# A woven attention unit in five TensorE pieces instead of three, and the scaling of r moved later on VectorE

## The diff under test

`second` is split into the first two coarse levels (`second`), the other two (`third`) and the products with the state (`fourth`); the pairs become `fifth`. One dense tile stands between any two pieces that follow each other. The number and kind of matmuls stay the same. The wait for `start_ready` stands ahead of the first coarse half. On VectorE the multiplication that scales r for the next unit moves from behind the placing of the coarse levels to behind the preparing of the next unit's pairs, which is ahead of that unit's coarse operands and of its carried state.

```diff
--- before.py
+++ after.py
@@ -543,8 +543,6 @@
                 n, _, k = unit_of(b, i)
                 for g in PLACED[:3]:
                     place(n, k, g, WOVEN)
-                if has_next(b, i):
-                    scale_r(*next_of(b, i))
 
         def place_pairs(b, i):
 
@@ -554,6 +552,7 @@
                     place(n, k, g, WOVEN)
                 if has_next(b, i):
                     prepare_pairs(*next_of(b, i))
+                    scale_r(*next_of(b, i))
 
         def prepare(b, i, levels=COARSE):
 
@@ -974,9 +973,15 @@
             pe.wait_ge(coarse_ready, n + 1)
             pe.wait_ge(placed, len(PLACED) * n + 3)
             pe.sem_inc(pe_held, 1)
-            for i, g in enumerate(COARSE):
-                last = level(g, LEVELS, i * HP * W // 2)
-            last.then_inc(coarse_done, 1)
+            coarse_levels(0)
+            coarse_levels(1)
+
+        def coarse_levels(half):
+
+            for i in range(2 * half, 2 * half + 2):
+                last = level(COARSE[i], LEVELS, i * HP * W // 2)
+            if half:
+                last.then_inc(coarse_done, 1)
 
         def pairs(n, k, home):
 
@@ -1073,14 +1078,26 @@
                 from_window(1 - k, 1).then_inc(y_done, 1)
 
         def second(b, i):
+
+            n, _, k = unit_of(b, i)
+            if not begun(b, i):
+                pe.wait_ge(start_ready, n + 2)
+                pe.wait_ge(coarse_ready, n + 1)
+                pe.wait_ge(placed, len(PLACED) * n + 3)
+                pe.sem_inc(pe_held, 1)
+                coarse_levels(0)
+
+        def third(b, i):
+            if not begun(b, i):
+                coarse_levels(1)
+
+        def fourth(b, i):
+            n, _, k = unit_of(b, i)
+            from_state(n, k)
+
+        def fifth(b, i):
             n, _, k = unit_of(b, i)
             pe.wait_ge(start_ready, n + 2)
-            if not begun(b, i):
-                coarse(n)
-            from_state(n, k)
-
-        def third(b, i):
-            n, _, k = unit_of(b, i)
             pairs(n, k, WOVEN)
 
         def v_tile(b, i):
@@ -1158,58 +1175,70 @@
         def batch(b):
             first(b, 0)
             v_tile(b, 0)
+            second(b, 0)
             v_tile(b, 1)
-            second(b, 0)
+            third(b, 0)
             v_tile(b, 2)
+            fourth(b, 0)
             before(b, 5)
             u_tile(b, 0)
-            third(b, 0)
+            fifth(b, 0)
             before(b, 6)
             v_tile(b, 3)
             first(b, 1)
             v_tile(b, 4)
+            second(b, 1)
             v_tile(b, 5)
-            second(b, 1)
+            third(b, 1)
             before(b, 7)
+            fourth(b, 1)
             u_tile(b, 1)
-            third(b, 1)
+            fifth(b, 1)
             s_part(b, 0, 0)
             s_part(b, 0, 1)
             u_tile(b, 2)
             first(b, 2)
             s_part(b, 1, 0)
+            second(b, 2)
             s_part(b, 1, 1)
-            second(b, 2)
+            third(b, 2)
             out_tile(b, 0)
+            fourth(b, 2)
             u_tile(b, 3)
-            third(b, 2)
+            fifth(b, 2)
             s_part(b, 2, 0)
             s_part(b, 2, 1)
             first(b, 3)
             out_tile(b, 1)
+            second(b, 3)
             u_tile(b, 4)
-            second(b, 3)
+            third(b, 3)
             s_part(b, 3, 0)
+            fourth(b, 3)
             s_part(b, 3, 1)
-            third(b, 3)
+            fifth(b, 3)
             out_tile(b, 2)
             u_tile(b, 5)
             first(b, 4)
             s_part(b, 4, 0)
+            second(b, 4)
             s_part(b, 4, 1)
-            second(b, 4)
+            third(b, 4)
             out_tile(b, 3)
+            fourth(b, 4)
             u_tile(b, 6)
-            third(b, 4)
+            fifth(b, 4)
             s_part(b, 5, 0)
             s_part(b, 5, 1)
             first(b, 5)
             out_tile(b, 4)
+            second(b, 5)
             u_tile(b, 7)
-            second(b, 5)
+            third(b, 5)
             s_part(b, 6, 0)
+            fourth(b, 5)
             s_part(b, 6, 1)
-            third(b, 5)
+            fifth(b, 5)
             s_part(b, 7, 0)
             s_part(b, 7, 1)
 
```

## What the kernel has to compute

```python
for t in range(S):                       # attention, per batch and head
    cur = einsum('bhd,bhe->bhde', u * k[t], v[t])
    y[t] = einsum('bhd,bhde->bhe', r[t], state + cur)
    state = w * state + einsum('bhd,bhe->bhde', k[t], v[t])

h = relu(x @ w_in); u, v = halves(h)     # first network, x is y of all heads
v = (v - mean(v)) / sqrt(var(v) + 1e-6)
x = (u * (w_spatial @ v + b_spatial)) @ w_out

h = relu(x @ w_in2)                      # second network
x = (h * sigmoid(conv3(h))) @ w_out2
```

## Where the time went without the edit

| What | before |
|---|---|
| median of three runs | 685.22 us (683.7 to 689.55) |
| the profiled execution's own time | 683.3 us |
| its span in the profile | 681.5 us |
| TensorE matmul busy (PE) | 635.9 us, 93% |
| TensorE weight load busy (PEld) | 601.2 us, 88% |
| VectorE busy (DVE) | 448.1 us, 66% |
| ScalarE busy (ACT) | 284.9 us, 42% |
| GpSimd busy (POOL) | 239.8 us, 35% |
| mean granted clock of TensorE | 0.945 |

### One profiled run, no edit

One profiled execution on the slowest core, in us unless ns is written; L12 is line 12 of the kernel. 1 busy time (PEld: TensorE's weight loads), 2 busy tenths in 40 slices (PEclk: granted clock), 3 DMA queues, 4 the chain that ended last, 5 costly groups with the idle time before them and its releaser, 6 DMA issues. The chain is left out here.

```text
span 681.5 us, 21972 instructions
## 1 busy us (share of the span) xinstructions
PE 635.9 (93%) x9456; PEld 601.2 (88%) x9456; DVE 448.1 (66%) x782; ACT 284.9 (42%) x619; POOL 239.8 (35%) x198
## 2 busy tenths in 40 slices
PE   4979888999899998998899899899999999999998
PEld 4979677998788897987899789798999999999997
DVE  6676588568758774767656734322787777777874
ACT  4254344222135121236212216433755755765664
POOL 3454424231116221225123102564345435433433
PEclk9585699999989998998989989999999999999999
DMA  7465521334311425231423200600504205200101
GB/s 242 141 189 170 141 66 40 89 104 137 101 29 39 162 71 165 66 101 40 135 58 109 84 19 30 253 2 1 140 1 128 80 1 134 75 1 1 71 0 70
DMA packets 34999, 59.44 MB, mean 87 GB/s; under 512 B 2912, under 2 KB 27616, under 8 KB 34912
## 3 DMA queue, kind: packets, MB, share of 16 engines
q1 hardware_dynamic: 30208, 51.11, 23.9%
q0 software_dynamic: 4704, 7.08, 4.1%
HBM read 41.66 MB, written 16.52 MB: 85 GB/s over the span
## 5 line engine op out<-in xcount | busy, mean ns | idle before, releaser
L1461 POOL TENSOR_TENSOR gated<-work,gated 128x383 fp32r<-128x383 f32 x64 | 77.2, 1225 | 117.9 <-ACT gated L1380 117.9
L64 PE MATMUL psum<-w,vn 128*128 128x384 f32 x576 | 110.4, 344 | 2.7 <-POOL vn L663 1.3
L64 PE MATMUL acc<-w,gated 128*128 128x384 f32 x576 | 106.1, 338 | 0.4 <-POOL gated L1461 0.4
L64 PEld LDWEIGHTS psum<-w,vn 128*128 128x128 f32 x576 | 100.3, 191 | 6.0 <-POOL vn L663 2.6
L64 PEld LDWEIGHTS acc<-w,gated 128*128 128x128 f32 x576 | 101.3, 188 | 0.8 <-POOL gated L1461 0.8
L967 PE MATMUL psum<-lev 48*64 48x32 f32 x3840 | 75.5, 232 | 15.9 <-issue 11.1
L967 PEld LDWEIGHTS psum<-lev 48*64 48x64 f32 x3840 | 70.1, 148 | 22.7 <-issue 22.6
L412 DVE COPY_PREDICATED blocks<-mask,psum 128x256 f32<-128x256 int32 x96 | 49.0, 510 | 52.9 <-ACT blocks L728 22.5
L728 ACT ACTIVATE gated<-work 128x384 fp32r<-128x384 f32 x32 | 16.8, 524 | 136.7 <-DVE work L517 133.7
L1430 DVE SCALAR_TENSOR_TENSOR work<-hidden,convw,work 128x383 f32<-128x383 f32 x64 | 62.9, 982 | 3.1 <-ACT work L1363 3.0
L64 PE MATMUL psum<-gated,w 128*128 128x384 f32 x288 | 62.2, 364 | 1.7 <-POOL gated L669 1.7
(11 more groups left out here) (86 smaller groups left out, 1003.1 us busy)
## 6 DMA issues: line engine op xcount, KB each, us to landing
kr<-in_kr SPq DMA_DIRECT2D x24, 448.0 KB, 4.0
kv<-in_kv SPq DMA_DIRECT2D x24, 416.0 KB, 3.7
w_raw<-in_w SPq DMA_DIRECT2D x10, 768.0 KB, 7.0
first_out<-x2s SPq DMA_DIRECT2D x18, 384.0 KB, 3.2
attention_out<-y SPq DMA_DIRECT2D x48, 96.0 KB, 2.3
x_in<-attention_out SPq DMA_DIRECT2D x8, 576.0 KB, 4.8
x_other<-first_out POOLq DMA_DIRECT2D x4, 1152.0 KB, 7.6
out_dram<-out SPq DMA_DIRECT2D x24, 192.0 KB, 2.0
```

The source lines that it names most:

```text
L64: last = pe.matmul(out, left(a, k), right(c, k), start=(first and k == ks[0] and n == 0), stop=(final and k == ks[-1] and n == 2))
L1461: pool.tensor_tensor(gated[:, g % 2, 1, lo:hi], work[:, g % 2, lo:hi], gated[:, g % 2, 0, lo:hi].bitcast(fp32), ALU.subtract).then_inc(g_l ...
```

## On the chip

Run time went up by 3.6%.

The changed kernel takes 706.21 us (median of 4 runs, 703.66 to 710.52) against 684.46 us for the kernel before in the same comparison. The ratio is 1.0363, with a 95% interval of 1.0311 to 1.0416: slower by 3.6%, and above the range that was forecast.

The account below looks back on a forecast made before the run. The prediction took TensorE's own order to set the end of the woven stretch, with other engines mostly waiting for it. From 685 us it took 21 us of gain and added 22 us of new waits: about 687 us, range 674 to 700 us.

Parts of the forecast that it names:

- this wait: Before the coarse levels in woven units: TensorE waits for VectorE's start state, 1.3 us on average over 17 units, 22 us.
- the cost of cutting the run: TensorE's woven units: neither the dense work nor the number of thin matmuls changes; no cost was set for cutting.
- the slack before: Between the start state and the coarse levels: 0.64 us in the unit at 133.38 us, 0.7 to 1.6 us in three others.
- the unit that it worked out: Unit at 133.38 us: start 1.66 us earlier, start state 0.69 us later, slack 0.64 us; new wait about 1.7 us.
- The stops inside the thin runs: TensorE idle with no releaser in coarse levels and state products: about 14 us in woven units, mostly removed by thinner pieces.
- The gain from the clock: Dense tiles slowed by the lower clock after stops cost about 10 us; most of this and the stops goes, 21 us together.
- strongest way to the slow side: Woven units: new waits exceed the old stops and lower the clock themselves, 702 us; slower by over 1% had chance 0.33.

## Review

### Why the prediction was wrong

The changed kernel is 3.6% slower mainly because TensorE now waits for the start state. Its run of coarse levels (thin matmuls of 48x32) may begin only when VectorE has written the start state of the next unit. In the woven stretch, in which the attention units stand between dense tiles (308.9 us before), TensorE waits 22.2 us for it, in 14 waits; before the change it was 0.6 us. Three runs show that this decides the outcome. With the coarse levels still cut, but the first half put back behind two dense tiles, those waits came to 2.4 us and the kernel to 683.74 us, a ratio to the kernel before of 0.9992 (0.9951 to 1.0034). With the five pieces left as they are and VectorE's scaling of r and of two coarse levels left out, the kernel took 676.74 us, and the same omission in three pieces took 678.74 us. With only the scaling of r put back in its old place, the waits fell to 13.9 us and the kernel to 691.02 us.

The prediction had this wait, and its size. What failed is what it set beside it: it put the cost of cutting the run at nothing, and that cost was 11.0 us; and it counted on 10 us from a higher clock, of which none came.

Point by point:

- **The wait was forecast, and its size was right.** The prediction took 1.3 us in each of 17 units, 22 us, from a dense tile of 1.66 us, a scaling of 0.69 us and the slack before. Measured were 22.2 us. In the unit that it worked out, 1.7 us were forecast and 1.61 us measured. That the totals agree to 0.2 us is partly luck: 14 units waited and not 17, by 1.6 us on average and not 1.3 us.
- **The stops inside the thin runs did go.** These are idle times of TensorE with no releaser in the profile. The forecast put them at about 14 us in the woven units and removed most of them. In the middle of a run they fell from 11.1 us to 0.7 us. The rest before, 5.4 us, were no such stops: they stood ahead of the pairs, four times, until VectorE had finished placing the coarse products (its last copy ended 0.1 us earlier each time), and 3.0 us of that kind are left.
- **The gain from the clock did not come: this step failed.** The prediction took 21 us as the gain from about 14 us of stops and 10 us of lower clock behind them. The time lost to the lower clock in the woven stretch is 12.0 us before and 12.2 us after. These are from one profile each; the mean clock of the whole span was 0.932 to 0.951 in the four executions of the changed kernel and 0.928 to 0.959 in those of the kernel before, so no rise shows there either. The stops that had brought the clock down were gone, but the new waits brought it down in their turn. After a wait of 2.54 us a dense tile took 4.21 us where the same tile takes 2.34 us at the higher level: the granted clock had gone to 1.2 from 2.4 GHz. Other waits left it alone: after one of 1.53 us the next dense tile took 1.84 us, the usual time, though after another of 1.53 us it took 2.64 us. With the scaling of r put back, the waits were 0.6 us shorter each and the loss to the clock was 5.3 us, in the fastest of four executions. The prediction had named new waits that are longer than the old stops and lower the clock themselves as its strongest way to the slow side, at 702 us. The clock did go that way, and the cost of cutting, which no branch of the prediction held, came on top. The Trainium skill ("TensorE: Matmul & The Clock Gate", "HAM oscillation — how this bites in real kernels") describes a kernel that waits for DMA between its groups of matmuls and starts each group at the lower level. The trace agrees that a wait between matmuls can do this, and shows that not each wait did.
- **The cutting is not free: this term was missing, and that step failed too.** The prediction said that neither the dense work nor the number of thin matmuls changes, and left it at that. Both are true, yet TensorE's work at the full clock in the woven stretch (its busy time less what the lower clock cost) rose from 278.2 to 289.2 us, by 11.0 us. Half of the coarse levels takes 1.06 us from its start to the next tile's, where the whole took 1.89 us in one run (0.95 for a half); a dense tile alone takes 1.77 us, where two in a row took 1.66 us each. The cost is there without most of the waits too: with VectorE's scaling left out as above, the work is 289.4 us in five pieces against 279.3 us in three.
- **The sum.** 21.6 us more waiting for the start state, 0.9 us for a gate of VectorE, 11.0 us for the cutting and 0.2 us for the clock, less 10.4 us of stops and 2.4 us of waits for the placing, make 20.9 us. The woven stretch grew by 20.7 us. The forecast had 22 us less 21 us. Its cost fell short by the 11 us of cutting, and its gain was about 8 us too large: 12.8 us came, all from the stops and the placing, and nothing from the clock.
- **Where the loss was split.** Of the 22.2 us, the later scaling of r accounts for 8.3 us, since putting it back left 13.9 us. It accounts for more of the time: 691.02 us instead of 706.21 us. In three pieces the later scaling alone took 690.54 us, a ratio of 1.0128 (1.0047 to 1.0208), with only 1.7 us of waiting for the start state in its one profile; what it costs there is not settled. With the first half put back behind two tiles, the kernel with the late scaling was level with the kernel before.

Starting the run earlier without cutting it also made the waits for the start state, 19.4 us. It took 745.03 us, because the copy of the coarse products on ScalarE, and with it the placing on VectorE, then stood behind a dense tile that TensorE made later; 22.9 us of waits ahead of the pairs came of it.

### What to carry to other kernels

Before a piece of work is moved one tile earlier on the busiest engine, add up the loop that it closes: from the last thing the helper engine waits for, through that engine's fixed order, to the operand the piece needs. Here VectorE's chain, from the pairs of one unit to the start state that the next coarse levels need, took 7.5 us of the 8.1 us that TensorE's order left for it in the unit that was worked out. One tile less (1.66 us) and one multiplication more (0.69 us) made it too long there, and in 14 of 17 units. Whether an interleaving pays shows only when the cuts, the waits and the clock are counted together; here each cut had a price of its own even when nothing waited.

### What the runs showed of the hardware that was not expected

Switching between matmuls of 48x32 or 48x64 and dense tiles costs TensorE time at the full clock. In five pieces instead of three, 33 more thin runs (two in each of 17 units, but one in the first) cost 11.0 us in the woven stretch, 0.33 us for each. With the first half put back behind two dense tiles, one more run in each of 16 units cost 8.2 us, so the cost does not go by the count of runs. It goes by what stands between them. A dense tile of 128x384 alone between thin runs takes 1.77 us, 0.11 us more than in a pair; the coarse levels in two halves take 2.12 us, 0.23 us more than whole. An estimate from these steps is 0.67 us for a unit in five pieces, which has four dense tiles alone, and 0.45 us for a unit with one cut, which has two: 11.4 and 7.7 us over 17 units, against 11.0 and 8.2 us measured.

The stops of 1.5 to 3.3 us inside a run of about 160 thin matmuls came in five units of 17 before, for 11.1 us, and the profile names no releaser for them. With the run cut in three they were down to one of 0.7 us; started earlier but left whole, the run had 9.2 us of them again, in five places. So cutting the run is what removes them. What TensorE waits for there is not shown and was not tried.
